# Fused linear-attention and two MLPs on one core: the per-channel decay chain moved off GpSimd, its steps, the weight splits and the scatters re-placed

## Chip, cores and metric

The kernel runs on one core of one Trainium2 chip. The metric is the device time of one execution in microseconds (us), as the median of several runs.

## What is computed

The reference is an attention-like recurrence over 768 tokens for 4 batches of 8 heads of size 48, followed by two MLPs over the resulting 3072 tokens of 384 features:

```python
scale = np.minimum(mag, 0.999) / (mag + 1e-06)      # mag = |a_re + i a_im|
for t in range(S):
    S_re, S_im = ar*S_re - ai*S_im + outer(k_t, v_t), ar*S_im + ai*S_re
    y[t] = q_t @ S_re
h = x @ w_in;  x = (h * clip(h + 3, 0, 6) / 6) @ w_out          # 384 -> 2048 -> 384
out = ((x @ w1) * (x @ w2)) @ w3 @ w_out2                       # 384 -> 1024 -> 1024 -> 384
```

## The kernel before

The recurrence is done by chunks of 128 tokens. The decays are complex numbers, one for each channel and token; the kernel takes their logarithm and their angle ("turns"), sums both along the tokens, and multiplies q and k by exp(+-sum of logs) and by cos and sin of the summed angle. After that a chunk is a few matrix products. Three chunks make a unit of 384 tokens; there are 8 units. All matrix products of the MLPs are done as three products of a high and a low half of each operand, so each operand needs a rounding (the high half) and a subtraction (the low half).

The program is one hand-written order on each engine: `for u in range(-2, 8)`, and inside it 16 slots `sl`. From unit 0 on, slot n = 16u + sl does one column block of the first MLP: TensorE runs `gemm1(n)` (9 products) and `gemm2(n-2)` (9 products); for block n ScalarE makes `t_sb` (relu, L1015), VectorE `g_sb` (L1198), ScalarE the high half `gH` (L1005), GpSimd the low half `gL` (L1309). `g_sb` and `t_sb` are single buffers, so VectorE's step of block n+1 waits for GpSimd's of block n. At slot 1 of a unit ScalarE and VectorE evacuate the previous unit's result (L375, L404), and `gemm2` of the new unit's first block (slot 2) waits for both.

The unit loop carries two more streams. `chunk(u, sl, stage)` places the three stages of a chunk of unit u+1: TK (TensorE transposes k; ScalarE and VectorE copy it to `Kc`, `Ks`), S one slot later (scores; VectorE masks them into `AT`, L1221), and YU one slot later again (outputs, copied by ScalarE, L1036, and VectorE, L1227; new state `Z`). In unit -1 these stand at slots 0 to 8, in unit 0 at 4, 8, 12 and on, in later units at 1, 5, 9 and on. `steps(u, sl)` places steps t = 0 to 15 of the decay chain of unit p: p = 0 in unit -2, p = 1 in units -1 and 0, p = u+2 in unit u. A unit's chain, with full-tile passes of 128x1152:

- t 1: squares (GpSimd, L1289, L1291, for p > 1); t 2 to 8: logs, exps and first scan (L1110) on VectorE and ScalarE
- t 9: arctangent (ScalarE, L991); t 10: turns and their scan (VectorE, L1139, L1147), q times its decay (GpSimd, L1297); t 11: wrap to one turn (VectorE, L1151, L1153), k times its decay (GpSimd, L1297)
- t 12: sine, absolute value, cosine and two table loads (ScalarE, L994 to L998)
- t 13: products with the cosine (VectorE, L1162) and with the sine (GpSimd, L1302; for p = 0 VectorE, L1167)

When both are done, `scatter(g)` on SyncE's queue moves a chunk's q and k from feature-major tiles to head-major tiles `F` with ten DMAs (L643 to L647, for cosine and sine). In the slots from unit 0 on VectorE does its chain steps ahead of the chunk work of the same slot.

In the prologue TensorE multiplies w3 by w_out2 (64 products of L866, 8 row blocks in 5 banks; `W3_MM` and `W3_COPY` say in which slots they run and are copied), the copies are stored to DRAM from a ring of three buffers (L674), the MLP's weights are loaded in eight pieces (`load_w`, L656; pieces 4 to 7 overwrite w3's region and wait for its last product) and split into halves (`SPLIT_H` on ScalarE, L360; `SPLIT_L` on GpSimd, L364).

## Time and profile before

| | |
|---|---|
| median of 3 runs | 1075.39 us (1074.17 to 1079.45) |
| the profiled execution | 1078.01 us, its span 1076.2 us |
| TensorE matmul busy, of the span | 914.1 us, 85% |
| VectorE, ScalarE, GpSimd busy | 472.2, 408.4, 381.0 us |
| relu, `g_sb`, `gH`, `gL` of a block, mean | 0.58, 0.55, 0.51, 1.22 us |
| unit 0 starts | 129.92 us |
| x2 of units 0 to 7 evacuated at | 237.8, 324.9, 406.0, 485.8, 566.9, 648.0, 712.8, 767.6 us |
| second MLP pair | from there to the end |

Busy time of TensorE is modelled from pipelined matmuls, and is not TensorE at its peak. Differences of the evacuation times give the length of a unit as the next one sees it. A bracket behind a row gives the idle time before an instruction and what ended it.

### The profile page before, as it was taken

How to read it: one execution, taken by the hardware profiler on the slowest of the kernel's cores; microseconds unless marked ns; L12 is line 12 of the kernel's file. 1: busy time of each engine (PE TensorE's matmuls, PEld its weight loads, DVE VectorE, ACT ScalarE, POOL GpSimd, SP SyncE). 2: the span in 40 equal slices, each digit the busy share in tenths (PEclk: the TensorE clock that was granted, in tenths of full speed). 3: DMA queues.
4: the chain of work that ended last, by engine and by line, in shares of the span. 5: the costliest groups of instructions: out<-in, count | busy, mean ns of one | idle time of the engine just before them, and what ended most of it. 6: DMA issues, size and time to landing. Idle time of an engine off the chain costs nothing.

```text
span 1076.2 us, 14778 instructions
## 1 busy us (share of the span) xinstructions
PE 914.1 (85%) x5721; PEld 837.6 (78%) x5721; DVE 472.2 (44%) x589; ACT 408.4 (38%) x629; POOL 381.0 (35%) x242
## 2 busy tenths in 40 slices
PE   6338448868889889889889879998999999999996
PEld 3126348868889789889789879997888888888886
DVE  5837166755836846836846833224211111212111
ACT  4514435344445345345345443344322222212121
POOL 1610473363354363364364362235221213212211
PEclk9758689988989989989989989999999999999999
DMA  9334514224233224233224223160101010101000
GB/s 346 137 97 113 168 44 111 68 85 117 66 89 95 84 86 98 84 94 96 78 85 113 70 51 98 37 229 1 52 1 57 2 59 1 59 1 59 1 30 31
DMA packets 85720, 85.85 MB, mean 80 GB/s; under 512 B 8208, under 2 KB 77968, under 8 KB 85648
## 3 DMA queue, kind: packets, MB, share of 16 engines
q1 hardware_dynamic: 85648, 84.87, 26.8%
q8 instruction: 48, 0.79, 0.3%
q14 instruction: 24, 0.20, 0.1%
HBM read 45.22 MB, written 11.01 MB: 52 GB/s over the span
## 4 chain that ended last, share of the span: by engine, by line
issue 35%; PE 31%; POOL 21%; DVE 5%; SPq 2%; ACT 1%; DMA 1%; POOLq 0%; DVEq 0%; ACTq 0%
POOL gL L1309 12%; PE hb L913 9%; PE acc L935 7%; PE bQ L913 5%; PE bR L913 5%; POOL QKs L1297 4%; POOL QKs L1302 3%; PE bP L935 2%; DVE W L1147 1%; POOL woutL L364 1%; PE acc L792 1%; POOL W L1291 1%; POOL W L1289 1%; PE hb L772 1%; DVE W L1139 1%
## 5 line engine op out<-in xcount | busy, mean ns | idle before, releaser
L1309 POOL TENSOR_TENSOR gL<-g_sb,gH 128x384 fp32r<-128x384 f32 x128 | 156.1, 1219 | 355.9 <-ACT gH L1005 355.9
L772 PE MATMUL hb<-xHL,winH 128*128 128x384 f32 x768 | 173.1, 364 | 21.0 <-DMA xHL<-yHL 17.5
L1198 DVE SCALAR_TENSOR_TENSOR g_sb<-t_sb,hb 128x384 f32<-128x384 f32 x128 | 70.4, 550 | 237.5 <-POOL gL L1309 126.4
L772 PEld LDWEIGHTS hb<-xHL,winH 128*128 128x128 f32 x768 | 144.7, 205 | 24.9 <-DMA xHL<-yHL 18.4
L792 PE MATMUL acc<-gH,woutH 128*128 128x384 f32 x384 | 134.5, 350 | 31.8 <-POOL gL L1309 30.9
L1324 POOL TENSOR_TENSOR pL<-p_sb,pH 128x512 fp32r<-128x512 f32 x48 | 67.0, 1396 | 231.9 <-ACT pH L1067 231.9
L792 PE MATMUL acc<-gH,woutL 128*128 128x384 f32 x384 | 134.0, 349 | 0.0
L792 PE MATMUL acc<-gL,woutH 128*128 128x384 f32 x384 | 133.4, 347 | 0.0
L1015 ACT ACTIVATE t_sb<-hb,cst 128x384 f32<-128x384 f32 x128 | 74.4, 581 | 130.3 <-PE hb L772 129.8
L1005 ACT CAST gH<-g_sb 128x384 fp32r<-128x384 f32 x128 | 65.3, 510 | 146.9 <-DVE g_sb L1198 146.8
L792 PEld LDWEIGHTS acc<-gH,woutH 128*128 128x128 f32 x384 | 75.2, 196 | 36.4 <-issue 36.3
L772 PE MATMUL hb<-xHL,winL 128*128 128x384 f32 x384 | 89.9, 343 | 0.0
L792 PEld LDWEIGHTS acc<-gH,woutL 128*128 128x128 f32 x384 | 75.8, 197 | 0.0
L792 PEld LDWEIGHTS acc<-gL,woutH 128*128 128x128 f32 x384 | 75.6, 197 | 0.0
L772 PEld LDWEIGHTS hb<-xHL,winL 128*128 128x128 f32 x384 | 71.5, 195 | 0.0
L1059 ACT COPY a_sb<-hb 128x512 f32<-128x512 f32 x48 | 28.1, 586 | 102.3 <-PE hb L913 102.3
L1257 DVE TENSOR_TENSOR p_sb<-a_sb,bQ 128x512 f32<-128x512 f32 x24 | 16.5, 688 | 109.8 <-PE bQ L913 94.0
L1257 DVE TENSOR_TENSOR p_sb<-a_sb,bR 128x512 f32<-128x512 f32 x24 | 16.5, 687 | 104.7 <-PE bR L913 99.7
L1067 ACT CAST pH<-p_sb 128x512 fp32r<-128x512 f32 x48 | 29.8, 621 | 85.5 <-DVE p_sb L1257 85.5
L841 PE MATMUL bP<-F,Z 128*64 128x128 f32 x320 | 34.1, 294 | 29.9 <-DVE AT L1221 29.9
L841 PEld LDWEIGHTS bP<-F,Z 128*64 128x64 f32 x320 | 20.6, 145 | 36.5 <-DVE AT L1221 35.5
L935 PE MATMUL acc<-woH,pL 128*128 128x384 f32 x144 | 48.7, 339 | 0.0
(150 smaller groups left out, 1817.8 us busy)
## 6 DMA issues: line engine op xcount, KB each, us to landing
...
F<-QKc SPq DMA_DIRECT2D x48, 146.2 KB, 3.2
F<-QKs SPq DMA_DIRECT2D x48, 146.2 KB, 3.2
...
```

The costliest lines, as they stand in the source:

```text
L772: mm = pe.matmul(o, w[:, kk * DF1 + ft * P:kk * DF1 + (ft + 1) * P], xv(u)[:, 2 * kk + part, :], start=(i == 0), stop=(i == 8))
L792: mm = pe.matmul(acc[m][:, 0:UNIT], w[:, ft * DM + m * P:ft * DM + (m + 1) * P], gg[:, (n % 3) * UNIT:(n % 3 + 1) * UNIT], start=(ft == 0 ...
L841: pe.matmul(o[r], Z[:, b * D:b * D + YM], qk(F[g % 2])[:, b, 0:P], start=True, stop=False)
L913: mm = pe.matmul(bk[n % 2][:, :], w[:, kk * DF2 + ft * P:kk * DF2 + (ft + 1) * P], x[:, o:o + UNIT2], start=(i == 0), stop=(i == 8))
L935: mm = pe.matmul(acc2[tb][:, 0:DM], pp[:, o:o + P], w[:, ft * DM:(ft + 1) * DM], start=(ft == 0 and i == 0), stop=(ft == FT2 - 1 and i == 2))
L1005: act.copy(gH[:, (n % 3) * UNIT:(n % 3 + 1) * UNIT], g_sb[:, :]).then_inc(s["hswish_high"], 1)
L1015: act.activation(t_sb[:, :], hb[n % 2][:, 0:UNIT], ACT.Relu, bias=THREE_C).then_inc(s["relu_done"], 1)
L1198: dve.scalar_tensor_tensor(out=g_sb[:, :], in0=t_sb[:, :], scalar=6.0, in1=hb[n % 2][:, 0:UNIT], op0=ALU.min, op1=ALU.mult).then_inc(s["hs ...
L1257: dve.tensor_tensor(p_sb[:, (n % 2) * UNIT2:(n % 2 + 1) * UNIT2], a_sb[:, (n % 2) * UNIT2:(n % 2 + 1) * UNIT2], bb[n % 2][:, :], ALU.mult) ...
L1297: pool.tensor_tensor(qkv(QKs)[:, :, i, :], qkv(QKs)[:, :, i, :], blocks(gg), ALU.mult).then_inc(s[done], 1)
L1309: pool.tensor_tensor(gL[:, (n % 3) * UNIT:(n % 3 + 1) * UNIT], g_sb[:, :], gH[:, (n % 3) * UNIT:(n % 3 + 1) * UNIT].bitcast(F32), ALU.subt ...
L1324: pool.tensor_tensor(pL[:, (n % 3) * UNIT2:(n % 3 + 1) * UNIT2], p_sb[:, (n % 2) * UNIT2:(n % 2 + 1) * UNIT2], pH[:, (n % 3) * UNIT2:(n % ...
```

## The change

- GpSimd keeps only the low halves (`gL`, the weights). The two squares go to ScalarE (t 0), the decays of q and k (t 10, t 11) and the sine products (t 15) to VectorE. The factor 1/pi of the turns is applied behind the scan by a ScalarE pass (t 12), and the half turn is added within the scan, so that VectorE's pass L1139 falls away. The cosine now comes before the sine.
- The steps are spread over t 0 to 15. In unit 0 the rest of p = 1 stands two steps to a slot in slots 0 to 2, p = 2 starts in slot 3, and its t 13, 14 and 15 all stand in slot 15.
- VectorE does its chunk work first in a slot and its chain steps last.
- YU comes two slots behind S in units from 1 on (slots 4, 8, 12), and at 6, 10, 13 in unit 0.
- All 64 products of w3 run in unit -2, with copies at slots 9 to 11 and in unit -1 at slots 0 to 2; `load_w(4..7)` is issued at unit -1's slot 0.
- The weight splits: piece 0 in unit -1 at slots 0 and 1, pieces 4 and 1 at its slots 8 and 9, the other five in unit 0 at slots 1, 3, 5, 7 and 9, both halves, in the order in which the slots need them.
- q and k are laid out by chunk, so that chunks 0 and 1 of a unit are scattered together (`scatter_pair`, five DMAs for the cosine at t 14 and five for the sine at t 15; for p = 0 the sine's from ScalarE's queue), and the last chunk by itself at the first YU (`scatter_last`, ten DMAs).

The diff, cut to its core; waits on the renamed semaphores `f_pair_dma` and `f_last_dma`, and VectorE's t 2 to 8, each moved to a later step or a step ahead with the same instructions, are left out:

```diff
-        SPLIT_H = {(-2, 8): (0,), (-2, 9): (1,), (-2, 10): (2,), (-2, 13): (3,), (-1, 9): (4, 5), (-1, 10): (6, 7)}
-        SPLIT_L = {(-2, 14): (0,), (-1, 2): (1,), (-1, 5): (2,), (-1, 8): (3,), (-1, 10): (4,), (-1, 11): (5,), (-1, 12): (6,), (-1, 13): (7,)}
+        ORDER_W = (0, 4, 1, 5, 2, 6, 3, 7)
+        SPLIT_H = {(-1, 0): (0,), (-1, 8): (4,), (-1, 9): (1,), (0, 1): (5,), (0, 3): (2,), (0, 5): (6,), (0, 7): (3,), (0, 9): (7,)}
+        SPLIT_L = {(-1, 1): (0,), (-1, 8): (4,), (-1, 9): (1,), (0, 1): (5,), (0, 3): (2,), (0, 5): (6,), (0, 7): (3,), (0, 9): (7,)}
+        def w_ready(i):
+            return ORDER_W.index(i) + 1
         def steps(u, sl):
             if u == -2:
                 return [(0, sl)]
             if u == -1:
-                return [(1, sl + 1)] if sl < 9 else []
+                return ([(1, 0)] if sl == 0 else []) + ([(1, sl + 1)] if sl < 9 else [])
             if u == 0:
-                return ([(1, sl + 10)] if sl < 4 else []) + ([(2, sl - 2)] if sl >= 3 else [])
+                return {0: [(1, 10), (1, 11)], 1: [(1, 12), (1, 13)], 2: [(1, 14), (1, 15)],
+                        3: [(2, 0), (2, 1)], 15: [(2, 13), (2, 14), (2, 15)]}.get(sl, [(2, sl - 2)])
             return [(u + 2, sl)] if u + 2 < NU else []
-        W3_MM = {-2: {5: 40}, -1: {0: 3, 1: 3, 2: 3, 3: 3, 4: 2, 5: 2, 6: 2, 7: 2, 8: 4}}
-        W3_COPY = {(-2, 14): (0, 1), (-2, 15): (2, 3, 4), (-1, 3): (5,), (-1, 6): (6,), (-1, 8): (7,)}
...
-        STAGE = {"TK": 0, "S": 1, "YU": 2}
+        STAGE = {-1: ((0, 3, 6), (1, 4, 7), (2, 5, 8)), 0: ((3, 7, 11), (4, 8, 12), (6, 10, 13))}
         def chunk(u, sl, stage):
             if not -1 <= u < NU - 1:
                 return None
-            first, step = {-1: (0, 3), 0: (4, 4)}.get(u, (1, 4))
-            j, r = divmod(sl - first - STAGE[stage], step)
-            return CPU * (u + 1) + j if r == 0 and 0 <= j < CPU else None
+            at_ = STAGE.get(u, ((1, 5, 9), (2, 6, 10), (4, 8, 12)))[("TK", "S", "YU").index(stage)]
...
+                    (f[r + P - D2:r + D, 6, :], b[D2:D2 + 16, 2, :]), (f[r + P - D2:r + D, 7, :], b[D2 + 16:P, 2, :]))
+        def scatter_pair(eng, p, i):
+            eng.wait_ge(s[("cos_rotated", "sin_rotated")[i]], 2 * (p + 1))
+            if p > 0:
+                eng.wait_ge(s["y_summed"], CPU * p)
+            else:
+                eng.wait_ge(s["pads_cleared"], PADS)
+            r = (0, YM)[i]
+            f = F2[:, :].rearrange("p (c n) -> p c n", c=2)
+            b = (QKc, QKs)[i][:, 0:2 * KT * QK].rearrange("p (c n) -> p c n", c=2)
+            done = s["f_pair_dma"]
+            eng.dma_start(f[r:r + D, :, 0:3 * QK], b[0:D, :, :]).then_inc(done, 16)
+            eng.dma_start(f[r:r + D, :, 3 * QK:6 * QK], b[D:D2, :, :]).then_inc(done, 16)
+            eng.dma_start(f[r:r + P - D2, :, 6 * QK:8 * QK], b[D2:P, :, 0:2 * QK]).then_inc(done, 16)
+            eng.dma_start(f[r + P - D2:r + D, :, 6 * QK:7 * QK], b[D2:D2 + 16, :, 2 * QK:3 * QK]).then_inc(done, 16)
+            eng.dma_start(f[r + P - D2:r + D, :, 7 * QK:8 * QK], b[D2 + 16:P, :, 2 * QK:3 * QK]).then_inc(done, 16)
...
                         for i in range(PIECES // 2, PIECES):
                             load_w(i)
                     if (g := chunk(u, sl, "YU")) is not None:
                         if g % CPU == 0:
-                            scatter(g + 2)
+                            scatter_last(g // CPU)
                         if g + 2 < NC:
                             load_v(g + 2)
                         store_x(g)
                     for p, t in steps(u, sl):
                         if t == 12 and p + 1 < NU:
                             load_a(p + 1)
-                        if t == 13:
-                            scatter(CPU * p)
-                            scatter(CPU * p + 1)
+                        if t == 14:
+                            scatter_pair(sp, p, 0)
+                        if t == 15 and p > 0:
+                            scatter_pair(sp, p, 1)
                     if sl == 3 and u >= 1:
                         store_x2(sp, u - 1)
...
             def pre(p, t):
-                if t == 1 and p <= 1:
+                if t == 0:
                     act.wait_ge(s["a_dma"], 32 * (p + 1))
-                    if p == 1:
-                        act.wait_ge(s["sin_rotated"], 2)
+                    if p > 0:
+                        act.wait_ge(s["sin_rotated"], 2 * p)
                     act.activation(W2[:, :], AI[:, :], ACT.Square).then_inc(s["squares"], 1)
+                    if p > 0:
+                        act.activation(W1[:, :], AR[:, :], ACT.Square).then_inc(s["squares"], 1)
...
+                if t == 10:
                     act.wait_ge(s["atan_arg"], p + 1)
-                    act.activation(W2[:, :], W2[:, :], ACT.Arctan, scale=-4.0).then_inc(s["atan_done"], 1)
+                    act.activation(W2[:, :], W2[:, :], ACT.Arctan, scale=-1 / QUARTER_TURN).then_inc(s["atan_done"], 1)
                 if t == 12:
+                    act.wait_ge(s["turns_summed"], KT * (p + 1))
+                    act.mul(W2[:, :], W1[:, :], float(1 / np.pi)).then_inc(s["turns"], 1)
+                if t == 13:
                     act.wait_ge(s["turns_wrapped"], p + 1)
-                    act.activation(W2[:, :], W1[:, :], ACT.Sin, scale=TWO_PI).then_inc(s["sin_turns"], 1)
                     act.activation(W3[:, :], W1[:, :], ACT.Abs).then_inc(s["turns_abs"], 1)
                     act.wait_ge(s["turns_abs"], p + 1)
                     act.activation(W3[:, :], W3[:, :], ACT.Sin, scale=-TWO_PI, bias=HALF_PI).then_inc(s["cos_turns"], 1)
+                    act.activation(W2[:, :], W1[:, :], ACT.Sin, scale=TWO_PI).then_inc(s["sin_turns"], 1)
                     act.preload_act_table_set("natural_log_exp_and_others")
+                if t == 15 and p == 0:
...
-                if t == 9:
+                if t == 10:
...
                     dve.tensor_copy(fs, fc).then_inc(s["f_column"], 1)
                 if t == 10:
+                    dve.wait_ge(s["q_decays"], p + 1)
+                    dve.wait_ge(s["q_dma"], 16 * (p + 1))
+                    dve.tensor_tensor(part(QKs, 0), part(QKs, 0), tokens(AI), ALU.mult).then_inc(s["q_decayed"], 1)
+                if t == 11:
                     dve.wait_ge(s["atan_done"], p + 1)
-                    dve.scalar_tensor_tensor(out=W2[:, :], in0=W2[:, :], scalar=float(1 / np.pi), in1=W3[:, :],
-                                             op0=ALU.mult, op1=ALU.add).then_inc(s["turns"], 1)
-                    dve.wait_ge(s["turns"], p + 1)
                     dve.wait_ge(s["mid_decays"], p + 1)
                     if p % 2:
                         dve.wait_ge(s["total_kept"], p // 2 + 1)
                     for j in range(KT):
                         o = slice(j * UNIT, (j + 1) * UNIT)
-                        dve.tensor_tensor_scan(W1[:, o], ONE_C.broadcast_to([P, UNIT]), W2[:, o],
-                                               total[:, j:j + 1] if p % 2 else 0.0, ALU.mult, ALU.add).then_inc(s["turns_summed"], 1)
+                        dve.tensor_tensor_scan(W1[:, o], W2[:, o], W3[:, o], total[:, j:j + 1] if p % 2 else 0.0,
+                                               ALU.add, ALU.add).then_inc(s["turns_summed"], 1)
                 if t == 11:
-                    dve.wait_ge(s["turns_summed"], KT * (p + 1))
...
+                    dve.wait_ge(s["k_dma"], 16 * (p + 1))
+                    dve.tensor_tensor(part(QKs, 1), part(QKs, 1), tokens(AR), ALU.mult).then_inc(s["k_decayed"], 1)
+                if t == 12:
+                    dve.wait_ge(s["turns"], p + 1)
+                    dve.tensor_scalar(W3[:, :], W2[:, :], ROUND, ROUND, ALU.add, ALU.subtract).then_inc(s["turns_rounded"], 1)
                     dve.wait_ge(s["turns_rounded"], p + 1)
-                    dve.tensor_tensor(W1[:, :], W1[:, :], W2[:, :], ALU.subtract).then_inc(s["turns_wrapped"], 1)
...
+                                          float(np.pi), None, ALU.mult).then_inc(s["total_kept"], 1)
+                if t == 14:
+                    dve.wait_ge(s["q_decayed"], p + 1)
+                    dve.wait_ge(s["k_decayed"], p + 1)
+                    dve.wait_ge(s["cos_turns"], p + 1)
+                    for i in range(2):
+                        dve.tensor_tensor(part(QKc, i), part(QKs, i), tokens(W3), ALU.mult).then_inc(s["cos_rotated"], 1)
+                if t == 15:
+                    dve.wait_ge(s["sin_turns"], p + 1)
+                    for i in range(2):
+                        dve.tensor_tensor(part(QKs, i), part(QKs, i), tokens(W2), ALU.mult).then_inc(s["sin_rotated"], 1)
...
                                                  ).then_inc(s["hswish"], 1)
                         if sl == 1 and u > 0:
                             evac_x2_dve(dve, u - 1)
-                        for p, t in steps(u, sl):
-                            pre(p, t)
                     if (g := chunk(u, sl, "TK")) is not None and not last_of_batch(g):
                         dve.wait_ge(s["kT_psum"], 2 * carried(g) + 2)
                         dve.wait_ge(s["kv_summed"], carried(g))
                             z_add(g)
                             if g % CPU < CPU - 1:
                                 z_decay(g)
-                    if n is None:
-                        for p, t in steps(u, sl):
-                            pre(p, t)
+                    for p, t in steps(u, sl):
+                        pre(p, t)
                     if u == NU - 1 and sl in (5, 7, 9):
                         i = (sl - 5) // 2
                         hi, lo, raw = w2parts[i]
...
-                        pool.wait_ge(s[ready], p + 1)
-                        pool.wait_ge(s[landed], 16 * (p + 1))
-                        pool.tensor_tensor(qkv(QKs)[:, :, i, :], qkv(QKs)[:, :, i, :], blocks(gg), ALU.mult).then_inc(s[done], 1)
-                if t == 13 and p > 0:
-                    pool.wait_ge(s["sin_turns"], p + 1)
-                    for i in range(2):
-                        pool.wait_ge(s["cos_rotated"], 2 * p + 1 + i)
-                        pool.tensor_tensor(qkv(QKs)[:, :, i, :], qkv(QKs)[:, :, i, :], blocks(W2), ALU.mult).then_inc(s["sin_rotated"], 1)
             def low_g(n):
...
+        return by_feature(n).swapaxes(2, 3)
+    laid["qk_x"] = _np.ascontiguousarray(_np.stack([by_chunk("q"), by_chunk("k")], 4)).reshape(P, -1)
     for n in ("a_re", "a_im"):
```

## Rows read from the trace of the kernel before

**Rows 1.** The page: its first line

```profile
span 1076.2 us, 14778 instructions
```

**Rows 2.** ScalarE timeline: evacuations in units 1, 2, 6 (start, length)

```profile
237.77 0.87 ACT L375 ACTIVATE x_sb<-acc 128x384 f32<-128x384 f32 x2 [0.98 <-PE acc L792]
...
324.88 0.87 ACT L375 ACTIVATE x_sb<-acc 128x384 f32<-128x384 f32 x2 [0.98 <-PE acc L792]
...
648.00 0.87 ACT L375 ACTIVATE x_sb<-acc 128x384 f32<-128x384 f32 x2 [1.08 <-PE acc L792]
```

**Rows 3.** Windows: units 0, 3, 6 (length; PE, PEld, DVE, ACT, POOL busy; clock)

```profile
129.92:234.45 104.53, 76.57 (x508) 72.74 (x509) 65.53 (x71) 44.29 (x65) 54.51 (x28) 0.88 0.27 73
401.44:482.31 80.87, 70.59 (x532) 68.53 (x532) 49.14 (x66) 39.09 (x64) 36.39 (x23) 0.94 0.33 90
648.00:712.80 64.80, 64.80 (x510) 63.73 (x508) 19.54 (x37) 21.15 (x43) 16.08 (x16) 1.00 0.35 110
```

**Rows 4.** Waits of TensorE in the steady unit, 401.44 to 482.31

```profile
PE acc L792 <- POOL gL L1309: 4.4, 2, 2.2
PE bP L841 <- DVE AT L1221: 4.2, 2, 2.7
PE bR L822 <- DVE Ks L1212: 1.7, 1, 1.7
```

**Rows 5.** Timelines of ScalarE, GpSimd, TensorE: end of that decay chain

```profile
461.36 1.28 ACT L994 ACT_TABLE_LOAD   x1
...
463.73 1.15 ACT L995 ACTIVATE W<-W 128x1152 f32<-128x1152 f32 x1
...
467.48 0.51 ACT L1005 CAST gH<-g_sb 128x384 fp32r<-128x384 f32 x1
...
468.07 0.99 POOL L1309 TENSOR_TENSOR gL<-g_sb,gH 128x384 fp32r<-128x384 f32 x1 [5.61 <-ACT gH L1005]
...
471.81 6.38 POOL L1302 TENSOR_TENSOR QKs<-QKs,W 128x1152 f32<-128x1152 f32 x2
...
469.20 0.66 PE L792 MATMUL acc<-gH,woutH 128*128 128x384 f32 x1 [2.24 <-POOL gL L1309]
```

**Rows 6.** TensorE timeline, prologue: before unit 0 starts

```profile
34.63 1.45 PE L866 MATMUL hb<-wo_sb,w3t_sb 128*128 128x384 f32 x4
...
77.32 2.05 PE L822 MATMUL bQ<-F 128*128 128x128 f32 x8 [12.36 <-ACT Kc L1030]
...
129.92 2.29 PE L772 MATMUL hb<-xHL,winH 128*128 128x384 f32 x6 [15.13 <-DMA xHL<-yHL]
```

**Rows 7.** Timelines of SyncE, ScalarE in the prologue; DMA issues

```profile
60.23 0.75 SPq L643 DMA_DIRECT2D F<-QKc  x1
...
73.47 1.54 SPq L674 DMA_DIRECT2D w3o_dram<-x_sb  x3
...
115.70 2.43 SPq L656 DMA_DIRECT2D woutL_raw<-in_moe_w_out_dram  x4
...
75.65 1.02 ACT L1044 COPY x_sb<-hb 128x384 f32<-128x384 f32 x2 [20.17 <-DMA w3o_dram<-x_sb]
...
F<-QKc SPq DMA_DIRECT2D x48, 146.2 KB, 3.2
```

**Rows 8.** Timelines of VectorE, then GpSimd: decay chain of unit 0

```profile
20.42 2.65 DVE L1110 TENSOR_TENSOR_SCAN W<-keep,AR 128x384 f32<-128x384 f32 x3
...
36.91 8.93 DVE L1147 TENSOR_TENSOR_SCAN W<-cst,W 128x384 f32<-128x384 f32 x3
...
51.59 2.63 DVE L1162 TENSOR_TENSOR QKc<-QKs,W 128x1152 f32<-128x1152 f32 x2 [3.37 <-ACT W L997]
...
54.32 5.85 DVE L1167 TENSOR_TENSOR QKs<-QKs,W 128x1152 f32<-128x1152 f32 x2
...
32.20 11.98 POOL L364 TENSOR_TENSOR winL<-winL_raw,winH 128x1536 fp32r<-128x1536 f32 x3
```

**Rows 9.** Groups by line (busy us, mean ns): low halves of weights

```profile
L364 POOL TENSOR_TENSOR woutL<-woutL_raw,woutH 128x1536 fp32r<-128x1536 f32 x4 | 13.6, 3438 | 63.0 <-ACT woutH L360 63.0
```

More of the change, by code:

```diff
@@ L59 @@
 FD = 10
+QUARTER_TURN = float(np.float32(np.pi / 4))
 ROUND = 1.5 * 2.0 ** 23
@@ L111, in mixer_mlp_kernel @@
         QKc = at("QKc", KT * CPU * QK)
-        F = [at(f"F{i}", H * QK) for i in range(2)]
+        F2 = at("F2", 2 * H * QK)
+        F = [F2[:, i * H * QK:(i + 1) * H * QK] for i in range(2)]
         Kc = at("Kc", DM + YM - D)
@@ L614, in load_q @@
                 else:
-                    for r in range(2):
-                        sp.wait_ge(s[f"f_dma{r}"], 16 * FD * ((CPU * p + 1 - r) // 2))
+                    sp.wait_ge(s["f_pair_dma"], 16 * FD * p)
+                    sp.wait_ge(s["f_last_dma"], 16 * FD * p)
                 sp.dma_start(qk(QKs)[:, :, 0:P], qk_src(p, 0)).then_inc(s["q_dma"], 16)
@@ L706, in _ @@
                         store_w3(i)
-                    if u == -1 and sl == 8:
+                    if u == -1 and sl == 0:
                         for i in range(PIECES // 2, PIECES):
@@ L1169, in fz, with part @@
+            def part(t_, i):
+                return rows_of(t_)[:, :, :, i * P:(i + 1) * P]
             def fz(g):
-                return qk(F[g % 2])[:, :, 2 * P:2 * P + 1].broadcast_to([P, H, D])
+                return qk(f_of(g))[:, :, 2 * P:2 * P + 1].broadcast_to([P, H, D])
             def z_add(g):
@@ L1317, in _ @@
                         low_g(n)
-                    for p, t in steps(u, sl):
-                        pre(p, t)
                     for i in SPLIT_L.get((u, sl), ()):
```

128 lines of the change are left out of this document (52 added, 76 removed).

## Prediction

> **What bounds the kernel now.** I read the page's first line [rows 1], then the evacuations, which cut the run into units [rows 2], then one window for each kind of unit [rows 3]. Unit 6 (648.00 to 712.80) does all of a unit's TensorE work without a decay chain: 64.80 us, TensorE never idle, clock 1.00. Unit 3 (401.44 to 482.31) does the same work beside a chain and takes 80.87 us at a mean clock of 0.94. So the chain costs 16.1 us a unit. The waits of TensorE there [rows 4] add up to 10.3 us: 4.4 for `gL`, 4.2 for masked scores, 1.7 for `Ks`. The other 5.8 us (80.87 - 64.80 - 10.3) is work at a lower clock after waits. No engine is full: VectorE 49.1, ScalarE 39.1, GpSimd 36.4 of 80.87 us. What matters is which instruction sits in front of which.
>
> The two `gL` waits [rows 5]: ScalarE's t 12 block runs from 461.36 to 467.48 between a block's relu and its high half, and `gemm2` starts 2.24 us late at 469.20; then GpSimd's sine products (6.38 us from 471.81) hold the low halves.
>
> Unit 0 starts only at 129.92, after 15.13 us of TensorE idle, and the first scores at 77.32, after 12.36 us [rows 6]. ScalarE stood 20.17 us before a copy of w3 at 75.65, because the store of an earlier copy was queued behind 20 scatter DMAs that SyncE issued from 60.23 to 73.47, some 0.66 us each; and SyncE stood before `load_w` until 115.70 with the last store of x behind it [rows 7]. Unit 0 takes 104.5 us, 76.6 of it TensorE busy [rows 3].
>
> **Prologue.** GpSimd no longer works beside VectorE in unit -2. The scans of the turns took 8.93 us while GpSimd split weights (11.98 us for three); the same three scans of another pair took 2.65 with GpSimd idle, and the sine products 5.85 against the cosine's 2.63 [rows 8]. One new thing stands in the way: ScalarE copies rows 0 and 1 of w3 ahead of the arctangent. The fifth bank's last product ended at 34.63 + 1.45 = 36.08 [rows 6]; with four blocks behind it at about 0.65 us (1.45 for two) the first is summed at 33.5. Two copies at 0.5 (1.02 for two [rows 7]), a table load (1.28) and a pass (1.15 [rows 5]) put the arctangent's end at 37.1. Then: scans 2.65; 1/pi pass 1.2; two VectorE passes, at most 2.4; absolute value 1.15; table load 1.28; cosine pass 1.25: 47.0. Cosine products 2.63, sine products 2.63: 52.4, against 60.2 (54.32 + 5.85) before.
>
> Five DMAs at 0.66 us on ScalarE's queue and 3.2 us to landing [rows 7] put F of chunks 0 and 1 at 58.9. Pair DMAs have twice the bytes; the issue may cost 0.66 to 1.3 us, so 0 to 3.3 us more. I take the low end, since the runs of bytes are longer and not more numerous. First scores: 59, against 77.3.
>
> From there unit 0 took 129.92 - 77.32 = 52.6 us. Gone are 24 products of w3 between the chunks (15.6 us at 0.65; they fill TensorE's wait in unit -2 now, up to 36.1 + 15.6 = 51.7, just ahead of the first transposes) and some 6 us in which SyncE sat before `load_w`. What stays is a chain chunk by chunk on one set of buffers: the first scatter of the last chunk (ten issues, 6.6 us) stands ahead of the store of x of chunk 0 in SyncE's queue, and ScalarE's next output copy waits for that store, so I count on 6 of the 21.6 us coming back: 52.6 - 21.6 + 6 = 37. Unit 0 starts at 96, **34 us earlier**. Bounds: nothing comes back, 90; all of it does and the issue is dear, 112.
>
> **Unit 0.** The splits that stood ahead of it are now in it: five pieces at 3.44 us on GpSimd [rows 9] and 1.5 on ScalarE. Off GpSimd go decays, squares and sine products. The start is as tight as before: arctangent, scans, 1/pi, wrap, ScalarE's 6.1 us block, and four product passes of 1.32 us follow one another in slots 0 to 2 (together some 27 us against 9.4 us of TensorE work), and transposes, scores and F's landing wait for that; I get the scores of chunk 3 some 35 us after the start, about as late as before, but one slot earlier in the program. Slot 15 holds t 13 to 15: 2.1 us for `gemm2` of block 15, and 2.9 for `gemm2` of the next unit's block 0. Splits beside VectorE cost another 8. Sum, from the start to the evacuation behind it: 35, 47.9 for slots 5 to 15 (unit 6's pace), 8, 2.1, 1.5 at the lower clock, and 10.3 for the next unit's slot 0, slot 1 up to the evacuation and the slow first blocks: about 104.8 for 107.8 (129.92 to 237.77 [rows 2]): **3 us less**. Bounds: if splits and VectorE never collide, 16 less; if every split holds VectorE and GpSimd's low halves for its 3.44 us, 5 x 3.44 = 17 us more, less what already counts in the 8, so 13 more than before at worst.
>
> At a split the Trainium skill, "SBUF — State Buffer", section "SBUF: two separate sides", says that GpSimd and a VectorE instruction with two SBUF inputs exclude each other for whole instructions. By that each split delays VectorE by up to 3.44 us; the trace agrees, with scans of 0.88 us each stretched to 2.98 beside splits [rows 8].
>
> **Units 1 to 5.** Base 64.8. By wait:
> - Scores: YU stands two slots behind S, and the masks ahead of the chain's steps: 4.2 us gone. The cover is a slot of 3.1 us; without it the step before (at most 4.0 us, scans and a pass) would show again.
> - `Ks`: the copy stands ahead of t 5: 1.7 us gone. It is finished some 0.5 us ahead of the scores, so this margin is thin.
> - Behind the waits: VectorE now waits in a slot for TensorE's scores with its chain step behind it. The largest, t 11 (2.65 + 1.32 = 4.0) and t 4 (3.4), delay the next `g_sb` by 2 to 3 us. `gemm2(n)` stands two slots behind `gemm1(n)`, 6.2 us, of which relu, `g_sb`, `gH` and `gL` need 3.1 (0.6, 0.6, 0.6, 1.1 and small gaps; `gH` and `gL` in [rows 5]): so 3.1 us of cover, and none of these shows.
> - ScalarE's squares at t 0 (2.3 us) wait for the sine products of the last slot.
> - t 13 does not shrink. ScalarE's block of 6.1 us [rows 5] starts when VectorE has wrapped the turns, and those (t 12) stand behind the chunk work of the same slot, 1.2 us after slot 13's relu. Relu 0.6, 1.2, 6.1, high half 0.6, low half 1.1: 9.6 us behind `gemm1(13)` for a `gemm2` due at 6.2. **3.4 us** wait (2.24 before).
> - Then VectorE is late: it gets block 14 only behind that, followed by cosine products, block 15, and sine products (2.63 each), then the squares, then high and low of block 0, relu and the evacuations. `gemm2` of block 0 needs the evacuations and comes **2.4 us** late. This is in the place of GpSimd's 6.38.
> - Clock: two waits again, close to each other. Before they went with 5.8 us; I take 3.4, since the second partly lies under the slow stretch of the first. Bounds 0 and 5.8.
> Sum: 64.8 + 3.4 + 2.4 + 3.4 = **74.0** (70.6 to 76.4). Units 2 to 5 were 80.8 in the mean ((648.00 - 324.88)/4 [rows 2]): 4 x 6.8 = **27 us less**. Unit 1 was 87.1 (237.77 to 324.88), having waited for F; with a slower start behind slot 15 I give it 76: **11 less**. VectorE's sum: 49.1 + 5.3 (four passes) - 1.35 (L1139) - 3.2 (scans no longer beside GpSimd) = 50 of 74 us. It is not the bound.
>
> ScalarE's part rests on table loads of 1.28 us: between 461.36 and 467.48 lie two loads and three passes of about 1.2, which fill the 6.1 us [rows 5]. The Trainium skill, "ScalarE: Activation LUTs", section "What ACT_TABLE_LOAD costs", has 2.66 us for a switch, with a drain of 1.38. By the page the block would be 8.9 us and every such wait 2.8 longer, some 1017 us in all; the trace speaks against it, so it gets no chance of its own.
>
> Units 6, 7 and the second MLP pair are unchanged.
>
> **Sum.** 1078.0 (the profiled execution; 1.8 outside the span) - 34 - 3 - 11 - 27 = 1003; that execution was 2.6 above the median, so **1000 us**.
>
> **Rivals.**
> 1. What the prologue gains, unit 0 gives back: unit 0 at its bound (+13 instead of -3) or the start at 112. Speaks for it: the tight chain in slots 0 to 2, five splits in it. Against: GpSimd loses more work there than it gets. 1017 to 1033, say 1020.
> 2. The units stay at 81, because waits for chain steps only change place (t 13 and the block 0 `gemm2`, with the full clock cost and `Ks` late). 1000 + 27 + 5 = 1032. Against: 64.8 + 5.8 + 5.8 is 76.4.
> 3. It goes better: the clock recovers in the units (70.6), unit 0 takes 90: 1000 - 17 - 12 = 971.
> 4. Slower than before: VectorE as the bound. Its place is slots 10 to 2 of units 1 to 5; it would have to lose 76 us, so a unit of 89, with VectorE's 50 us stretched by 39. GpSimd's 16 low halves of 1 us can hold it for 16 at most. It decides from 2 us extra for each of its 20 large passes. Over 1075.
> 5. The order of steps hides nothing and the time is unchanged: would need the prologue's 34 us to be off the path; the 15.13 and 12.36 us of idle TensorE [rows 6] speak against.
>
> **Chances.** Forecast (985 to 1015) 0.56; rival 1 0.15; rival 2 0.10; rival 3 0.13; rival 4 0.04; rival 5 0.02. The range 970 to 1034 takes in 1 to 3 but for their tails. Faster by over 0.5% (about what a measurement of this kernel can tell from none): 0.94; same 0.02; slower 0.04.
>
> **What would show it.** Start of unit 0 near 96, first scores near 59, sine products of p = 0 ended near 52. A steady unit of 74 us with no wait for `AT`, one of 3 to 4 us for `gL` at block 13 and one of 2 to 3 at block 0. Unit 0 near 100. It is wrong if waits for `Ks` or F appear in every unit, if passes of VectorE on the chunk layout cost much more than 1.32 us, or if ScalarE's queue of five DMAs holds the copies of k.

## The result, and the profile after

The changed kernel took 1023.74 us (median of 4 runs, 1023.09 to 1028.19) beside 1076.01 for the kernel before: a ratio of 0.952, 95% interval 0.9483 to 0.9556. It is faster. The forecast was 1000, its range 970 to 1034.

The profiled run took 1023.09 us. Its page begins:

```profile
span 1021.3 us, 14665 instructions
```

Three windows of the profile after, unit 0, a steady unit and unit 6 (columns as in [rows 3]):

```profile
101.56:214.32 112.76, 83.04 (x536) 77.80 (x537) 70.99 (x81) 59.88 (x80) 43.19 (x24) 0.84 0.31 77
365.17:440.35 75.18, 68.79 (x533) 66.80 (x532) 50.40 (x68) 42.29 (x67) 19.37 (x17) 0.95 0.39 96
590.53:658.29 67.76, 65.07 (x510) 63.69 (x509) 19.70 (x38) 21.16 (x43) 16.08 (x16) 1.00 0.34 95
```

The steady unit is 5.7 us shorter than the 80.87 of [rows 3], and GpSimd works 19.4 us in it for 36.4. TensorE's waits in it, the view that answers to [rows 4]:

```profile
PE acc L816 <- POOL gL L1325: 4.2, 1, 4.2
PE bQ L846 <- DMA F<-QKs: 2.2, 1, 2.2
```

The waits for `AT` and `Ks` are gone. Left are one for `gL`, and a new one: the scores of the next chunk wait for F. Each of units 1 to 5 has this pair, 4.2 to 4.8 us and 2.1 to 2.8 us, and unit 6 has the one for F alone. The timelines of ScalarE, TensorE, VectorE and SyncE at the end of that unit show both:

```profile
421.76 1.17 ACT L1023 ACTIVATE W<-W 128x1152 f32<-128x1152 f32 x1 [1.96 <-DVE W L1188]
422.94 1.28 ACT L1025 ACT_TABLE_LOAD   x1
424.24 1.26 ACT L1025 ACTIVATE W<-W,cst 128x1152 f32<-128x1152 f32 x1
425.40 1.14 ACT L1026 ACTIVATE W<-W 128x1152 f32<-128x1152 f32 x1
426.56 1.28 ACT L1027 ACT_TABLE_LOAD   x1
427.86 0.51 ACT L1036 CAST gH<-g_sb 128x384 fp32r<-128x384 f32 x1
429.58 0.66 PE L816 MATMUL acc<-gH,woutH 128*128 128x384 f32 x1 [4.16 <-POOL gL L1325]
433.82 3.44 DVE L1202 TENSOR_TENSOR QKs<-QKs,W 128x1152 f32<-128x1152 f32 x2
...
441.61 0.59 SPq L342 DMA_DIRECT2D F<-QKs  x1
...
446.90 1.16 PE L846 MATMUL bQ<-F 128*128 128x128 f32 x8 [2.73 <-DMA F<-QKs]
```

ScalarE's block of t 13 lies between VectorE's `g_sb`, begun at 421.64, and ScalarE's high half of it at 427.86, so `gemm2` starts 4.16 us late. VectorE's sine products then end at 437.3, SyncE issues the last of their five DMAs at 441.6, and TensorE gets the data at 446.9.

The prologue, where [rows 6, 7] stand for before: ScalarE's first copy of k, TensorE's first scores, SyncE's last scatter rows, ScalarE's second output copy, TensorE's first `gemm1`, and the page's row for a pair's cosine DMAs.

```profile
57.38 0.40 ACT L1059 COPY Kc<-bQ 128x288 f32<-128x288 f32 x1 [8.05 <-issue]
...
61.96 2.08 PE L846 MATMUL bQ<-F 128*128 128x128 f32 x8 [9.08 <-DMA F<-QKs]
...
70.71 4.05 SPq L670 DMA_DIRECT2D F<-QKc  x5
74.80 3.13 SPq L670 DMA_DIRECT2D F<-QKs  x5
...
83.85 0.58 ACT L1067 CAST yHL<-bP 128x512 fp32r<-128x512 f32 x1 [9.31 <-DMA xHL<-yHL]
...
101.56 2.29 PE L796 MATMUL hb<-xHL,winH 128*128 128x384 f32 x6 [6.10 <-DMA xHL<-yHL]
...
F<-QKc SPq DMA_DIRECT2D x16, 292.5 KB, 4.7
```

ScalarE did no work for 8.05 us before its copy of k at 57.38; from 52.30 on it was issuing its five DMAs, while TensorE had the transposes ready at 51.9.

Unit 0 starts 28.4 us earlier than before (101.56 for 129.92). It then takes 112.8 us to its evacuation at 214.32, against 107.85 before. TensorE's, VectorE's and GpSimd's timelines in its first slots, with TensorE's last wait in the unit:

```profile
123.11 0.66 PE L816 MATMUL acc<-gH,woutH 128*128 128x384 f32 x1 [8.02 <-POOL gL L1325]
124.24 5.85 DVE L1198 TENSOR_TENSOR QKc<-QKs,W 128x1152 f32<-128x1152 f32 x2
130.24 0.87 PE L832 MATMUL bQ<-cst,QKc 128*128 128x128 f32 x3 [3.91 <-DVE QKc L1198]
142.84 2.07 PE L846 MATMUL bQ<-F 128*128 128x128 f32 x8 [4.11 <-DMA F<-QKs]
...
210.15 0.66 PE L816 MATMUL acc<-gH,woutH 128*128 128x384 f32 x1 [5.76 <-POOL gL L1325]
...
123.34 3.47 POOL L398 TENSOR_TENSOR woutL<-woutL_raw,woutH 128x1536 fp32r<-128x1536 f32 x1 [0.38 <-ACT woutH L394]
126.75 2.12 POOL L1325 TENSOR_TENSOR gL<-g_sb,gH 128x384 fp32r<-128x384 f32 x1
```

The cosine products took 5.85 us beside a split (3.47) and a low half (2.12 for 1.0); the same two products took 2.63 in the prologue. The wait of 5.76 us at 210.15 stands behind ScalarE's t 13 in slot 15. The scores of chunk 3 start at 142.84, 41.3 us after the unit's start.

The evacuations of units 0 to 7 lie at 214.32, 290.08, 365.17, 440.35, 515.92, 590.53, 658.29 and 713.44, so the units from 1 on last 75.8, 75.1, 75.2, 75.6, 74.6, 67.8 and 55.2 us.

### The profile page after: what moved, and what is told of

Same layout as the page of the kernel before. It is cut to its first block, busy times and chain, and to the rows that moved or that the text cites. A ratio compares the mean times of both kernels' runs of the same rounds, so it can differ in the third digit from the quotient of the medians.

```text
span 1021.3 us, 14665 instructions
## 1 busy us (share of the span) xinstructions
PE 902.9 (88%) x5721; PEld 828.4 (81%) x5721; DVE 464.0 (45%) x610; ACT 430.1 (42%) x650; POOL 257.4 (25%) x200
## 4 chain that ended last, share of the span: by engine, by line
issue 39%; PE 36%; POOL 15%; DVE 4%; ACT 2%; DMA 2%; SPq 1%; ACTq 0%; POOLq 0%; DVEq 0%
POOL gL L1325 14%; PE hb L937 10%; PE acc L959 7%; PE bR L937 5%; PE bQ L937 5%; PE bP L959 2%; PE acc L890 2%; PE acc L816 2%; PE hb L796 1%; DMA F<-QKs 1%; PE hb L890 1%; DVE QKc L1198 1%; DMA wo_sb<-in_moe_w_out_dram 1%; PE bQ L846 0%; DVE W L1178 0%
## 5 line engine op out<-in xcount | busy, mean ns | idle before, releaser
L796 PE MATMUL hb<-xHL,winH 128*128 128x384 f32 x768 | 168.7, 356 | 11.4 <-DMA xHL<-yHL 7.8
L796 PEld LDWEIGHTS hb<-xHL,winH 128*128 128x128 f32 x768 | 139.5, 198 | 14.8 <-DMA xHL<-yHL 8.2
L1046 ACT ACTIVATE t_sb<-hb,cst 128x384 f32<-128x384 f32 x128 | 74.6, 583 | 108.0 <-PE hb L796 107.8
L816 PEld LDWEIGHTS acc<-gL,woutH 128*128 128x128 f32 x384 | 75.8, 198 | 0.0
L816 PEld LDWEIGHTS acc<-gH,woutL 128*128 128x128 f32 x384 | 75.8, 197 | 0.0
L846 PE MATMUL bQ<-F 128*128 128x128 f32 x192 | 29.2, 300 | 29.2 <-DMA F<-QKs 28.0
L846 PEld LDWEIGHTS bQ<-F 128*128 128x128 f32 x192 | 26.3, 208 | 32.7 <-DMA F<-QKs 30.5
## 6 DMA issues: line engine op xcount, KB each, us to landing
F<-QKc SPq DMA_DIRECT2D x16, 292.5 KB, 4.7
```

The source lines that it names most:

```text
L796: mm = pe.matmul(o, w[:, kk * DF1 + ft * P:kk * DF1 + (ft + 1) * P], xv(u)[:, 2 * kk + part, :], start=(i == 0), stop=(i == 8))
L816: mm = pe.matmul(acc[m][:, 0:UNIT], w[:, ft * DM + m * P:ft * DM + (m + 1) * P], gg[:, (n % 3) * UNIT:(n % 3 + 1) * UNIT], start=(ft == 0 ...
L846: mm = pe.matmul(bk[:, hh * P:(hh + 1) * P], qk(f_of(g))[:, b, P:2 * P], qk(f_of(g))[:, b, 0:P], start=True, stop=True)
L1046: act.activation(t_sb[:, :], hb[n % 2][:, 0:UNIT], ACT.Relu, bias=THREE_C).then_inc(s["relu_done"], 1)
```

## The experiments

Each kernel is the changed one with the edit shown, except where said. Ratios are to the kernel before on the same chip; the changed kernel's is 0.952. The intervals reach 4 to 5 us to either side, so differences of that size between these kernels are read from the traces and not from the times. The start of unit 0 varies too: the changed kernel and the five below that leave its prologue alone (the first three, and the two from "ScalarE's high half") have it between 101.2 and 103.9.

**VectorE's steps first again.** The part that the change's own description names, undone alone:

```diff
 if n is not None: evac_x2_dve(dve, u - 1)
+    for p, t in steps(u, sl): pre(p, t)
 ...chunk work of the slot...
-    for p, t in steps(u, sl): pre(p, t)
```

> The changed kernel with one part undone: in the slots of the first MLP VectorE does its chain steps ahead of the slot's chunk work again. My theory (the order on VectorE removed the waits for Ks and for masked scores): Ks is copied behind t 5 again and comes 1 to 2 us late in every unit with a chain, the masks are mostly covered by the two slots up to YU; 1 to 3 us a unit, 1029 to 1039 us against 1024. Rival (the units gained because GpSimd lost its full passes; VectorE's order is idle): 1024 within 3.

Measured: 1020.88 us, ratio 0.9471 (0.9422 to 0.9521), units 1 to 5 76.2, 74.1, 75.3, 74.7 and 74.3. My expectation failed: no `Ks` wait came, and the time is the rival's. TensorE's waits in the unit that ends at 438.90:

```profile
PE acc L816 <- POOL gL L1328: 2.1, 1, 2.1
PE bQ L846 <- DMA F<-QKs: 2.0, 1, 2.0
PE acc L816 <- ACT gH L1036: 0.9, 1, 0.9
```

No `AT` wait comes back: two slots between S and YU are enough without the order. With the turns wrapped earlier the `gL` wait of this unit halves, 2.1 us less, and units 2 to 5 are 0.5 us shorter in the mean (74.6 for 75.1); unit 6 is 2.3 us longer. So a `gL` wait is not simply the length of the loss.

**YU one slot behind S, as before.**

```diff
-((1, 5, 9), (2, 6, 10), (4, 8, 12))
+((1, 5, 9), (2, 6, 10), (3, 7, 11))
```

> The changed kernel with YU one slot behind S again in units from 1 on (slots 3, 7, 11). My theory (masks first is what took the wait for AT away; the second slot of distance is not needed): no wait for AT comes back, and since slot 12 is now free of chunk work the turns are wrapped earlier and the wait for the low half of block 13 falls by about 1 us a unit; 1016 to 1024. Rival (the distance took the 4.2 us away): the wait for AT is back with up to 4 us a unit, 1035 to 1045.

Measured: 1035.41 us, ratio 0.9606 (0.9555 to 0.9658), units 77.7, 77.5, 78.5, 78.0 and 75.6. The rival's time, but neither mechanism: the waits of a steady unit are 5.0 for `gL`, 2.2 for F, 0.7 for `Kc` and 0.4 for `gH`, none for `AT`. What the distance is worth here, 1 to 3 us a unit, I read as TensorE's chunk work in slot 12, which fills part of the stretch that the elementwise chain sets; that reading was not tested by itself.

**The sine products back on GpSimd** (for pairs after the first).

```diff
-VectorE, t == 15:          for i in range(2): QKs *= sin
+GpSimd, after low_g(n):    for i in range(2): QKs *= sin   # p > 0
```

> The changed kernel with the sine products of units p from 1 on given back to GpSimd at t 15. If full passes on GpSimd were a cost by themselves, they stand ahead of the low halves again and end some 3 us later than VectorE's: the scatter of F, the squares and block 0 come later, 3 to 6 us a unit, 1040 to 1055. If they were hidden, 1024 within 4.

Measured: 1035.97 us, ratio 0.9611 (0.9558 to 0.9665); units 77.6, 77.8, 78.2, 76.9 and 73.0. TensorE's wait for them, over the whole run:

```profile
PE bR L832 <- POOL QKs L1340: 11.3, 7, 4.1
```

In the steady unit (371.19 to 449.35) this wait is 1.3 us; a larger one, 2.9 us for `gH` of the next unit's block 0, is new there, and the `gL` wait at block 13 keeps its 4.2. The squares on ScalarE, with that high half behind them, wait for GpSimd to finish. Moving the sine products to VectorE is worth 10 to 12 us in all (by the ratios, 0.009 of 1076; by the medians, 12.2), less than I had put.

**The w3 products early, alone, in the kernel before.** All products of w3 in unit -2, its copies, stores and `load_w` early, nothing else:

```diff
-W3_MM = {-2: {5: 40}, -1: {0: 3, 1: 3, 2: 3, 3: 3, 4: 2, 5: 2, 6: 2, 7: 2, 8: 4}}
-W3_COPY = {(-2, 14): (0, 1), (-2, 15): (2, 3, 4), (-1, 3): (5,), (-1, 6): (6,), (-1, 8): (7,)}
+W3_MM = {-2: {5: FT2 * FT2}}
+W3_COPY = {(-2, 9): (0, 1), (-2, 10): (2,), (-2, 11): (3, 4), (-1, 0): (5,), (-1, 1): (6,), (-1, 2): (7,)}
```

> The kernel before with one part of the change: all products of w3 in unit -2, their copies and stores early, load_w(4..7) issued at unit -1's slot 0. My theory (the start of unit 0 is set by the w3 products, their stores and load_w in the queues): unit 0 starts at 108 to 118 instead of 129.9, 1054 to 1066 us against 1076. Rival (the decay chain of p = 0 and the scatters set it): unit 0 starts after 125, above 1070.

Measured: 1067.02 us, ratio 0.9898 (0.9848 to 0.9948). Unit 0 starts at 116.29, 13.6 us earlier: about half of the prologue's 28.4, but 6.4 of it is taken back in unit 0 (its evacuation comes 7.2 us earlier). The start is as I had expected, the time 1 us above my range.

**ScalarE's high half ahead of its t 13 block.** This and the next test what sets a steady unit's 75 us.

```diff
-for p, t in steps(u, sl): pre(p, t)
+for p, t in steps(u, sl):
+    if t != 13: pre(p, t)
 high_g(n)
+for p, t in steps(u, sl):
+    if t == 13: pre(p, t)
```

> The changed kernel, with one edit: in the slot of a pair's t 13, ScalarE takes the piece's high half of relu first and the block of three passes and two table loads (6.1 us) behind it; in the changed kernel the block comes first, and TensorE waits 4.2 to 4.8 us a unit for gL. Theory A (what sets a unit's length between t 11 and the next unit's slot 2 is the chain through ScalarE's block, VectorE's products and squares and the SBUF-to-SBUF transfers; TensorE's gL wait lies inside it): the gL wait goes or shrinks under 1.5 us, another wait for g or F grows in its place behind it, and the units give at most 1 us each: 1017 to 1023. Theory B (the gL wait is itself the loss): each of the five units from unit 1 on loses 4 us and the span is about 1000 (998 to 1006).

Measured: 1031.23 us (1025.03 to 1032.8), ratio 0.9558 (0.9508 to 0.9608). Units 1 to 5 last 76.2, 75.1, 74.9, 77.2 and 74.7 us. Waits of the steady unit from 367.69 to 442.61, which lasts 74.9 us:

```profile
PE hb L796 <- DVE g_sb L1241: 3.1, 1, 3.1
PE bQ L846 <- DMA F<-QKs: 2.1, 1, 2.1
PE acc L816 <- ACT gH L1036: 1.8, 1, 1.8
```

The `gL` wait is gone, waits for `g_sb` and `gH` stand in its place, and no unit from 1 to 6 is shorter by more than 0.3 us. That is theory A's mechanism, though the time is over its range: unit 6 now waits 4.1 us for F and lasts 71.7 (67.8 before the edit), and unit 4 came to 77.2.

**The chain two slots shorter.** On top of that edit, VectorE's products of t 14 and t 15 one slot earlier each, from unit 1 on. (The name counts both moves; the chain itself ends one slot sooner, in slot 14.)

```diff
-pre(p, t)
+if u < 1 or t < 14: pre(p, t)
+if u >= 1 and t in (13, 14): pre(p, t + 1)
```

> The kernel with the high half ahead of the block, and besides VectorE's products of the cosine at the end of slot 13 and those of the sine in slot 14 (units from 1 on), each a slot earlier. Theory A (the chain sets the length): the steady units come to 69 to 71 us (from 75.2), the wait of the copy of the key rows on F goes, unit 6 gives back its 2.7 us wait for F; 985 to 1000. Theory B (five units are bound by TensorE's own work at its granted clock or by its gL wait): no more than 1 us beside the run with the high half first alone.

Measured: 1006.62 us, ratio 0.9335 (0.9299 to 0.9372). The windows of a steady unit and of unit 6, the one wait of TensorE in the former (unit 6 has none), and ScalarE's and TensorE's timelines there:

```profile
366.31:437.97 71.66, 68.56 (x532) 67.16 (x531) 49.54 (x68) 42.29 (x66) 20.03 (x16) 0.95 0.40 101
...
581.41:646.21 64.80, 64.80 (x510) 63.74 (x509) 19.54 (x38) 21.16 (x44) 16.08 (x16) 1.00 0.29 87
...
PE hb L796 <- DVE g_sb L1241: 3.1, 1, 3.1
...
426.08 1.28 ACT L1027 ACT_TABLE_LOAD   x1
427.38 0.58 ACT L1046 ACTIVATE t_sb<-hb,cst 128x384 f32<-128x384 f32 x1
...
428.69 2.26 PE L796 MATMUL hb<-xHL,winH 128*128 128x384 f32 x6 [3.10 <-DVE g_sb L1241]
```

Units 2 to 5 last 71.6 to 71.9 us and unit 6 has its 64.80 of [rows 3] back; unit 1 lasts 77.1. Theory A's mechanism held, with less gain than its 985 to 1000 us. The waits for F (2.1 us) and for `gH` (1.8) are both gone, 3.9 us, and the steady unit is 3.3 us shorter than in the run before. So the time from the wrapped turns through the products to F's landing was the second loss. Of the 6.9 us left over 64.8, 3.1 is this wait. The other 3.8 is work that took longer: the clock was at its 1.2 GHz level behind the wait, and six products took 2.26 us for the usual 1.20. How much of the 3.8 is the clock, the run with x first shows below.

**All splits before unit 0.**

```diff
-SPLIT_H, SPLIT_L: pieces 4, 1 at (-1, 8), (-1, 9), and 5, 2, 6, 3, 7 at (0, 1), (0, 3), (0, 5), (0, 7), (0, 9)
+SPLIT_H = SPLIT_L = {(-1, 0): (0,), (-1, 1): (1,), (-1, 2): (2,), (-1, 4): (3, 4), (-1, 5): (5,), (-1, 6): (6,), (-1, 7): (7,)}
```

> All eight splits of the weight's pieces in unit -1, so none is left in unit 0. Theory A (unit 0 lasts 112.8 us because the splits of VectorE and GpSimd share it with the scans, and cos products beside a split take 5.85 us for 3.4): unit 0 starts 3 to 6 us later (104 to 108 for 101.6) and lasts 100 to 104 us: net 4 to 9 us less, 1015 to 1020. Theory B (unit 0 waits for what the prologue did not finish: the splits are not its bound): unit 0 starts later and lasts as long or the sum is the same: 1023 to 1030.

Measured: 1026.26 us, ratio 0.9519 (0.9484 to 0.9554). The time is theory B's. Unit 0 starts at 114.32 and lasts 104.9 us. Half of theory A held: without splits the unit is 7.9 us shorter, and chunk 3's scores come 38.3 us after its start (at 152.60) for 41.3. A later start by itself does not shorten it: in the eleven kernels with the splits in unit 0 it starts anywhere from 98.2 to 103.9 and lasts 111.8 to 113.9. But the start lost 12.8, more than that; 2.0 of this stood already at the first scores (64.00 for 61.96), ahead of any split that was moved, and 10.7 came behind them. VectorE's and GpSimd's timelines of the prologue say why:

```profile
91.59 8.56 DVE L1140 TENSOR_TENSOR_SCAN W<-keep,AR 128x384 f32<-128x384 f32 x3
...
91.03 7.46 POOL L398 TENSOR_TENSOR woutL<-woutL_raw,woutH 128x1536 fp32r<-128x1536 f32 x2 [1.04 <-ACT woutH L394]
```

**x of chunk 0 ahead of its last scatter rows** on SyncE, and w3's last three rows copied together.

```diff
-W3_COPY ... (-1, 0): (5,), (-1, 1): (6,), (-1, 2): (7,)
+W3_COPY ... (-1, 0): (5, 6, 7)
-if g % CPU == 0: scatter_last(g)
+if g % CPU == 0 and g > 0: scatter_last(g)
 ...store of x...
+if g == 0: scatter_last(0)
```

> SyncE stores x of chunk 0 ahead of the last scatter rows of chunk 0 (4.05 and 3.13 us of its queue), and the last three of w3's rows are copied together a slot or two earlier, so its 7.37 us wait shortens. Theory A (the prologue missed my figure by 5.6 us because x of chunk 0 stands behind these two in SyncE's queue, which the 9.31 us wait of ScalarE at y_high(1) shows): that wait shrinks to under 4 us, unit 0 starts 5 to 7 us earlier (95 to 97), 1016 to 1020. Theory B (unit 0's start is set by something beside it, or what is gained is given back as a longer unit 0): under 2 us of change.

Measured: 1020.62 us, ratio 0.9482 (0.9443 to 0.9521). ScalarE's wait fell from 9.31 to 3.02 us, and unit 0's first product, from TensorE's timeline:

```profile
77.94 0.58 ACT L1069 CAST yHL<-bP 128x512 fp32r<-128x512 f32 x1 [3.02 <-DMA xHL<-yHL]
...
98.22 2.29 PE L798 MATMUL hb<-xHL,winH 128*128 128x384 f32 x6 [5.63 <-DMA xHL<-yHL]
```

Unit 0 starts 3.3 us earlier, not 5 to 7. It lasts 111.8 us for 112.8, and unit 1 77.5 for 75.8.

**Short chain and x first together.** The edits of the chain two slots shorter (with the high half first in t 13's slot) and of x of chunk 0 first.

> The run with the chain two slots shorter, and x of chunk 0 stored ahead of its last scatter rows. Theory A (the prologue's 3 us and the units' 3.5 us each add up, since they lie in different stretches): 1006.6 - 3.1 = 1003.5, 1000 to 1006. Theory B (what the prologue gives is taken back in units 0 and 1, as unit 1 took 1.7 us back when x was first alone): 1006 to 1010.

Measured: 1002.23 us (1000.92 to 1003.2), ratio 0.9299 (0.926 to 0.9337). The times add up, as theory A had it. Units 1 to 6 last 74.2, 71.6, 70.0, 73.3, 70.0 and 66.2 us. In the unit of 73.3 the wait for F is back (1.6 us) beside one of 3.9 for `g_sb`. The window of the first unit of 70.0, and TensorE's one long wait in it:

```profile
357.96:427.93 69.97, 66.56 (x535) 64.58 (x534) 48.99 (x68) 42.09 (x66) 19.35 (x16) 1.00 0.40 101
...
420.35 1.30 PE L798 MATMUL hb<-xHL,winH 128*128 128x384 f32 x6 [3.11 <-DVE g_sb L1243]
```

Here the clock stayed up behind the same wait, and the unit is still 1.8 us longer than 64.8 and its waits (3.1 and 0.3). So of the 3.8 us above, the lowered clock accounts for some 2.0.

**The t 13 block cut in two.** With VectorE's products again where the change has them, and the high half and x first:

```diff
     W3 = |W1|; W3 = cos(W3)
-    W2 = sin(W1); load the exp/ln table
+if t == (13 if p < 3 else 14):
+    W2 = sin(W1); load the exp/ln table
```

> On the run with the two slots shorter chain: VectorE's order again as in the changed kernel (cosine products in slot 14, sine products in slot 15), but ScalarE's block of the pair's t 13 cut in two (absolute value, table load, cosine in slot 13; sine and table load in slot 14, behind that block's relu); x of chunk 0 is stored ahead of its last scatter rows. Theory A (what is left of a steady unit's 71.6 us over 64.8 is TensorE's one wait of 3.1 us for g_sb, behind ScalarE's undivided block, and the 3.7 us that the lower clock behind this wait costs): relu of block 14 starts 2.4 us earlier, that wait shrinks to 1 us or less, though a second one of about 1 us may appear a block later; the steady units come to 66 to 70 us, the whole to 980 to 1000. Theory B (the elementwise chain is the length, and its products come later here by 3 to 5 us than with the two slots shorter chain): the wait on F comes back, units 72 to 75, 1003 to 1018.

Measured: 1008.9 us, ratio 0.9366 (0.9323 to 0.941); units 74.0, 74.1, 71.6, 72.4 and 72.8. The `g_sb` wait shrank as theory A had it, but the time and the returned wait for F are theory B's. The one wait of 3.1 us became four, 0.6 for `g_sb`, 1.6 for `gL`, 1.7 for `gH` and 1.1 for F in the unit from 361.86.

**The split block, sine products a slot earlier, high half ahead of the squares of t 0.**

```diff
+if u >= 1 and t == 14: pre(p, 15)          # VectorE
-if t == 13: pre(p, t)                      # ScalarE, behind high_g(n)
+if u >= 1 and t in (0, 13): pre(p, t)
```

> On the run with the block cut in two: VectorE's sine products follow the cosine's in slot 14 (a slot earlier), ScalarE takes the high half ahead of the squares of t 0 too, and unit 0 keeps the changed kernel's order. Theory A (each small wait of a steady unit has its own place: 1.8 us on gH behind the squares, 1.8 us on F behind the late sine products): both go, a wait on g_sb of about 1 us stays for block 15, the steady units come to 67 to 70 us from 71.6 to 74.1, unit 6 to about 66, unit 0 gives 2 us back: 982 to 996. Theory B (a wait removed returns at the next block, since the elementwise engines have no room between t 12 and the next unit's slot 2): units stay at 71 to 73, 998 to 1008.

Measured: 1005.27 us, ratio 0.9334 (0.93 to 0.9369). Theory B. Window and waits of its steady unit:

```profile
359.09:430.78 71.69, 66.99 (x532) 64.22 (x532) 49.73 (x68) 41.96 (x67) 18.46 (x16) 1.00 0.41 101
...
PE hb L798 <- DVE g_sb L1244: 1.7, 2, 1.1
PE acc L818 <- POOL gL L1335: 1.6, 1, 1.6
PE acc L818 <- ACT gH L1039: 0.8, 1, 0.8
PE bQ L848 <- DMA F<-QKs: 0.7, 1, 0.7
```

Five short waits of 4.8 us in all, no lowered clock, and the same 71.7 us as one wait of 3.1 with it. Another 2.1 us over 64.8 is TensorE busy for longer (66.99 us), which no wait here explains.

**The short chain, with unit 0 in the change's order and the high half ahead of the squares.** ScalarE's condition is the one just shown, on the kernel of 1002.23.

> The run with the short chain and x of chunk 0 first (1002.2), with unit 0 in the changed kernel's order and the high half ahead of the squares of t 0 from unit 1 on. Theory A: unit 0 gives about 2 us back (its 13.8 us wait for QKc becomes the changed kernel's), the steady units stay at 70 to 73 since their 3.1 to 3.9 us wait for g_sb is untouched: 998 to 1002. Theory B (what unit 0 gives is given back in unit 1): 1001 to 1004.

Measured: 1001.86 us, ratio 0.9302 (0.9267 to 0.9338), no different from 1002.23. Unit 0 lasted 113.8 us either way, so my 2 us there were not to be had, and neither theory holds; the waits only bear other names (13.8 for `gL` in place of 17.0 for `QKc`).

The best of these is 7% faster than the kernel before and about 2% faster than the changed one.

## Why the prediction was right, and what it was off by

Faster was right, and from the places given: the start of unit 0 (28.4 us earlier) and units 1 to 5 (34.0 us) carry the gain, and units 0 and 6 give 7.9 us of it back. The profiled run gained 55 us, not 75. The time lies outside the 985 to 1015 that I gave 0.56, and inside the 1017 to 1033 of rival 1, to which I gave 0.15. Rival 1's path, unit 0 giving back what the prologue gains, is a part of it: unit 0 gave back 4.9 of the 28.4 us and makes 8 of the miss of 20 us. The other 12 lie elsewhere. Set against the sum (1003 for the profiled run, 1023.1 measured):

- **Prologue: -34, measured -28.4.** The chain of p = 0 went to plan: cosine products from 47.11, sine products ended at 52.3 for 52.4. First scores came at 62.0, not 59: the pair DMAs, which I had taken at the low end, were dear after all (five issues took 5.0 us for 3.3, and from the last of them to the scores it was 4.7 for 3.2). The other 2.6 us is the term for SyncE's queue: from the first scores to unit 0 it took 39.6 us for 37, so 8.6 came back and not 6. Storing x first returned 3.3.
- **Unit 0: 104.8, measured 112.8.** This is the largest error, +8.0. The 8 us for splits were right in size: without splits in it the unit takes 104.9, so they cost 7.9. What failed is the sum of the other terms, 96.8 us for 104.9. The first step of it is "I get the scores of chunk 3 some 35 us after the start": it was 41.3, and 38.3 without splits. The chain of slots 0 to 2, some 27 us, took 31.1 (28.0 without splits) up to the transposes of the sine side, and issues and landing behind it 10.2 (10.3) for the 8 left, the dear pair DMAs again. The second is slot 15 with t 13 to 15 in it: 2.1 us for `gemm2` of block 15 was 5.8 (5.6). The remaining 1.3 us stay open.
- **Unit 1: 76, measured 75.8.** I had chosen this figure without a sum behind it, and with x stored first the same code takes 77.5, so the hit is partly luck.
- **Units 2 to 5: 74.0 each, measured 75.1,** +4.4 in all. No `AT` and no `Ks` wait, as forecast. `gL` at block 13: 3.4, measured 4.2 to 4.8. The second wait was not where I put it: not `gemm2` of the next block 0 behind the evacuations (2.4), but the scores behind F (2.1 to 2.7), since SyncE issues five DMAs after the sine products. What is left over 64.80 and the waits is 3.2 to 4.0 for 3.4 of clock; that it is all clock is not shown.
- **Unit 6: unchanged, I said; +3.0.** It inherits unit 5's late F and waits 2.7 for it. Without that wait it is 64.80 again. The units' end was treated as if it had no neighbour.
- The rest of the run is 0.4 us shorter. Together 5.6 + 8.0 - 0.2 + 4.4 + 3.0 - 0.4 = 20.4 us (20.1 without the rounding of the forecast's terms).

Two of my own signs of being wrong came true. Waits for F appear in every unit from 1 to 6: transfers behind the sine products were in none of my terms for a steady unit. And the five DMAs on ScalarE's queue did hold the first copy of k (57.38, 5.5 us after the transposes), though the first scores waited for F until 61.96 in any case. VectorE was no bound, as forecast: 50.4 us of 75.2.

Some bounds of mine do not follow from their terms. Unit 0 without the 8 us for splits is 96.8, 11 below the kernel before and not 16; with 17.2 in place of the 8 it is 114.0, 6 above and not 13. Unit 0 at 90, in rival 3, is 15 less than 104.8 and not 12.

One reason of mine was wrong though its number held. I credited the missing `AT` wait to YU's two slots and to the masks ahead of the chain's steps. The order on VectorE alone gives nothing (1020.88 with it undone), and the `AT` wait stayed away with either undone singly. No run undid both in the changed kernel. The kernel before, where the wait stands [rows 4], differs in GpSimd's passes too, so whether one of the two is needed at all is not shown. Rival 5, that the order of steps hides nothing, was thus true of VectorE's. Nor were these parts tested by themselves: the squares and the decays off GpSimd, the cosine before the sine, and the scatter by pairs.

The `gL` wait was not by itself a loss to be got back: one run halved it, one removed it, and no unit shortened by more than 1.0 us. VectorE's products a slot earlier did it. What keeps a unit at 71.6 instead of 64.8 I still read as ScalarE's block: whole, it costs one wait and the clock behind it; cut, four or five waits. The wait of the whole block is seen in the timeline (`t_sb` at 427.38 right behind it); that the short ones are all its doing is not shown. Whether the whole chain moved one slot ahead would clear it stays open.
